# Attention with keys on the partitions: softmax sums from ones beside V, and X made transposed

**Profiler page.** The page is one execution under the profiler, slowest core; times in us unless marked ns, Lnnn a source line. Parts: engine busy times, 40 slices in busy tenths (PEclk is TensorE's granted clock), DMA queues, the critical chain, the costliest instruction groups (busy, mean ns, idle before and its releaser), DMA issues.

```text
span 1040.0 us, 16595 instructions
## 1 busy us (share of the span) xinstructions
PE 948.7 (91%) x5500; PEld 820.4 (79%) x5501; DVE 460.6 (44%) x958; ACT 386.2 (37%) x678; POOL 318.8 (31%) x213
## 2 busy tenths in 40 slices
PE   6999999999999899999999995299999999999970
PEld 6898988989988788888888784188888888888860
DVE  4887867778878322322332324352222222222234
ACT  3555645555555433444343434022222222222210
POOL 1112022021121122221331151570062356764745
PEclk9999989999999999999999997599999999999995
DMA  4334333253249400000110015781191679987748
GB/s 120 94 80 119 99 95 85 72 140 94 78 118 263 115 1 1 1 1 1 41 41 1 1 61 196 241 291 40 40 344 60 213 245 359 309 276 260 255 135 269
DMA packets 95889, 136.59 MB, mean 131 GB/s; under 512 B 30832, under 2 KB 52848, under 8 KB 95856
## 3 DMA queue, kind: packets, MB, share of 16 engines
q1 hardware_dynamic: 69424, 71.14, 22.8%
q0 software_dynamic: 18368, 50.34, 15.3%
q10 hardware_dynamic: 8064, 14.68, 4.1%
HBM read 103.11 MB, written 26.74 MB: 125 GB/s over the span
## 4 chain that ended last, share of the span: by engine, by line
PE 77%; DVE 6%; DMA 6%; POOL 4%; issue 3%; ACT 1%; SPq 1%; POOLq 0%; DVEq 0%; ACTq 0%
PE ps_scores L1344 13%; PE ps_o L1368 13%; PE ps_o L1165 9%; DMA qk_raw<-in_k_dram 5%; PE ps_scores L1145 5%; PE ps_scores L1237 4%; PE ps_scores L1239 4%; PE ps_scores L1238 4%; PE ps_scores L1353 2%; PE ps_a L1153 2%; PE ps_prep L1104 2%; PE ps_a L1224 2%; PE ps_a L1226 2%; PE ps_a L1225 2%; PE ps_b L1153 2%
## 5 line engine op out<-in xcount | busy, mean ns | idle before, releaser
L495 POOL TENSOR_TENSOR w_lo<-w_raw,w_hi 128x2048 fp32r<-128x2048 f32 (+1 forms) x44 | 168.0, 3825 | 345.5 <-DMA w_raw<-in_moe_w_out_dram 263.8
L1165 PEld LDWEIGHTS ps_o<-v_in,probs_T 128*128 128x128 f32 x1152 | 138.5, 194 | 16.6 <-DVE probs_T L833 11.3
L1165 PE MATMUL ps_o<-v_in,probs_T 128*128 128x64 f32 x1152 | 144.6, 276 | 3.4 <-DVE probs_T L833 2.2
L516 POOL TENSOR_TENSOR h_gate<-h_quad,h_over 128x512 f32<-128x512 f32 x48 | 61.8, 1288 | 218.7 <-ACT h_quad L676 218.7
L1031 DVE TENSOR_SCALAR h_relu<-ps_scores 128x512 f32<-128x512 f32 x27 | 18.7, 691 | 235.2 <-PE ps_scores L1344 235.2
L636 ACT ACTIVATE probs<-ps_scores,row_bias,row_scale 128x768 f32<-128x768 f32 x96 | 95.7, 997 | 5.8 <-DVE row_bias L828 5.3
L823 DVE TENSOR_REDUCE row_max<-ps_scores 128x1 f32<-128x768 f32 x96 | 91.4, 952 | 12.8 <-PE ps_scores L1145 11.3
L899 DVE TENSOR_TENSOR gT_lo<-h_gate,gT_hi 128x512 fp32r<-128x512 f32 x48 | 33.2, 693 | 129.7 <-ACT gT_hi L679 129.7
L1368 PE MATMUL ps_o<-w_hi,h_T_hi 128*128 x216 | 87.2, 404 | 0.0
L1344 PE MATMUL ps_scores<-w_hi,x_T_hi 128*128 x216 | 84.9, 393 | 1.5 <-DVE x_T_lo L1026 1.5
L1344 PE MATMUL ps_scores<-w_lo,x_T_hi 128*128 x216 | 84.7, 392 | 0.0
(11 more groups left out here) (204 smaller groups left out, 1824.7 us busy)
## 6 DMA issues: line engine op xcount, KB each, us to landing
w_raw<-in_moe_w_dram SPq DMA_DIRECT2D x32, 1024.0 KB, 7.0
w_hi<-in_moe_w_dram POOLq DMA_DIRECT2D x28, 1024.0 KB, 8.0
done_dram<-zero_row SPq DMA_DIRECT2D x1, 7936.0 KB, 31.3
x_rows<-rows_dram ACTq DMA_DIRECT2D x29, 256.0 KB, 5.0
done_dram<-y_rows ACTq DMA_DIRECT2D x27, 256.0 KB, 3.0
w_hi<-in_moe_w_in_dram POOLq DMA_DIRECT2D x8, 512.0 KB, 4.5
w_hi<-in_moe_w_out_dram POOLq DMA_DIRECT2D x8, 512.0 KB, 5.2
w_raw<-in_moe_w_in_dram SPq DMA_DIRECT2D x8, 512.0 KB, 5.1
```

The lines of the kernel that those rows point to most:

```text
L495: return pool.tensor_tensor(w_lo[:, slot, bass.ds(at, n)], w_raw[:, slot, bass.ds(at, n)], w_hi[:, slot, bass.ds(at, n)].bitcast(F32), ALU ...
L516: pool.tensor_tensor(gate[:], quad[:], over[:], ALU.add).then_inc(s_gate_made, 1)
L1165: ins = pe.matmul(ps_o[:, t * D:(t + 1) * D], PT[:, j, :], V[:, u, j, :], start=(j == 0), stop=(j == QT - 1))
```

**Starting point.**

| what | us |
|---|---|
| median of 3 runs (lowest to highest) | 1051.24 (1048.24 to 1053.82) |
| span of the profiled execution, first to last instruction | 1040.0 |
| first exponential starts | 18.69 |
| last product with V ends | 345.2 |
| dense layers' first matmul starts | 347.49 |
| TensorE busy | 948.7 (91%) |
| VectorE, ScalarE, GpSimd busy | 460.6, 386.2, 318.8 |
| TensorE busy in 30 to 60 us, 60 to 100, 200 to 250, 300 to 340 | 27.90, 38.60, 47.68, 39.08 |

**Reference program.**

```python
# attention: a key counts for a query only if 6 hash bits of both agree
q_bucket = sum((q @ proj > 0) * 2**arange(6));  k_bucket = likewise
s = where(q_bucket == k_bucket, (q @ k.T) / 8, -1e9)
p = exp(s - s.max(-1));  attn = (p / (p.sum(-1) + 1e-9)) @ v      # a row without a match averages v
x = attn.transpose(0, 2, 1, 3).reshape(1536, 512)
# dense layers: w_in 512x2048, w_out 2048x512
h = x @ w_in;  g = where(h >= 1, h, where(h <= -1, 0, (h + 1)**2 / 4));  x = g @ w_out
# 8 experts (512x1024, relu, 1024x512): the best two by noisy logits, mixed by softmax
```

**Modification.**

- The exponentials are formed with keys on the partitions (128 keys x 768 queries). They go as moving operand straight into the product with V, where V (64 columns) and 64 columns of ones are the stationary operand: one accumulation gives 64 rows of output, transposed, and 64 rows of sums. The transposes of the exponentials and their evictions go.
- The row maximum has to be known before: a separate fp32r product of the high parts alone (`scores`, queries on the partitions, 8 steps ahead) gives it, and one extra contraction row (row 96 of `A`) subtracts it. That row is filled by a 32x32 transpose on VectorE and four small DMAs for each head.
- The bits product has the projection as stationary and all 768 rows as moving operand; masks are read from it, with 12 partitions, without transposes.
- For each head, ScalarE evicts output and sums, one DMA turns the sums into columns, VectorE inverts, two DMAs (by way of device memory) spread the inverses over 64 partitions, and GpSimd normalizes (`normalize`) into X, which is thereby transposed already: the transposes of X go.
- GpSimd alternates pieces of weights with `normalize`. Two of eight pieces of `w_out` are loaded during attention, six after it. Loops are unrolled.

```diff
+        A = mem("op_a", [P, 3, 2 * QT, P], F32R)
+        VS = mem("v_sums", [P, 2, QT, 2 * D], F32)
+        Pf = mem("probs", [P, 3, S + 2], F32)
...
         @block.tensor
...
+            def raw_T(h):
...
                 for j in range(QT):
+                    ins = pe.transpose(ps_ab[:, j * P:(j + 1) * P], R[:, j, :], ident[:])
...
+            def bits(h, x):
...
+                at, end = ((0, BANK), (BANK, S))[x]
+                pe.matmul(ps_ab[0:KS, at:end], projx[:, :], TB[:, h % 2, :, :].rearrange("p j t -> p (j t)")[:, at:end],
+                          start=True, stop=True).then_inc(s_bits_ready, 1)
...
+            def scores(s):
...
+                wait(pe, s_max_made, s)
+                for at, end in ((0, BANK), (BANK, S)):
+                    ins = pe.matmul(ps_s[:, at:end], A[0:KS, h % 3, t, :], half_op(A, h, KS, 1)[:, at:end],
                                     start=True, stop=True)
...
-            def mask_T(n, c, ps=ps_p):
...
+            def scores_T(g):
+
+                n, c = divmod(g, QT)
                 if c == 0:
...
+                    pe.wait_ge(s_shift_in, 64 * (n + 1))
+                    pe.wait_ge(dup[n % 2], 16 * (n // 2 + 1))
+                    pe.wait_ge(s_lo_made, 2 * (n + 1))
+                wait(pe, s_exp_done, g)
+                for op, rows in ((A, KT), (Bo, P)):
+                    for at, end in ((0, BANK), (BANK, S)):
+                        ins = pe.matmul(ps_st[:, at:end], op[0:rows, n % (3 if op is A else 2), QT + c, :],
+                                        half_op(op, n, rows, 0)[:, at:end], start=(op is A), stop=(op is Bo))
...
-            def probs_T(g, b):
-                wait(pe, s_exp_done, g + 1)
-                for ps, j0 in ((ps_a, 0), (ps_b, HALF)):
-                    for j in range(HALF):
-                        ins = pe.transpose(ps[:, j * P:(j + 1) * P], Pr[:, b, (j0 + j) * P:(j0 + j + 1) * P], ident[:])
...
+            def values(g):
+
+                n, c = divmod(g, QT)
+                pe.wait_ge(s_exp_done, g + 1)
...
+                for at, end in ((0, BANK), (BANK, S + 2)):
+                    ins = pe.matmul(ps_po[:, at:end], VS[:, n % 2, c, :], Pf[:, g % 3, at:end],
+                                    start=(c == 0), stop=(c == QT - 1))
...
+            for g in range(FIRST_STEP, STEPS + 1):
+                if 0 <= g + 1 < STEPS:
+                    scores_T(g + 1)
+                if 0 <= g + 8 < STEPS:
+                    scores(g + 8)
+                if 0 <= g - 1 < STEPS:
+                    values(g - 1)
+                if (h := due(g, 15)) is not None:
+                    raw_T(h)
+                if (h := due(g, 13)) is not None:
+                    bits(h, 0)
+                if (h := due(g, 12)) is not None:
+                    bits(h, 1)
...
         @block.gpsimd
...
+            for n in range(HEADS - 1):
+                if n < HALF0 + LATE:
+                    wait(pool, s_xt_made, n)
+                    first_weights(n)
+                    pool.wait_ge(s_win_split, min(n + 1, HALF0))
+                    wait(pool, s_wout_split, n + 1 - HALF0)
+                normalize(n)
...
         @block.sync
...
+            def load_shift(h):
+                sp.wait_ge(s_shift_turned, h + 1)
+                for c in range(P // 32):
+                    sp.dma_start(A[SHIFT:SHIFT + 1, h % 3, 0:QT, 32 * c:32 * (c + 1)].bitcast(F32),
+                                 msT[32 * c:32 * c + QT, :]).then_inc(s_shift_in, 16)
...
+            def load_weights(i):
+                if i < HALF0:
+                    wait(sp, s_win_split, i)
+                    sp.dma_start(w_raw[:, 0, i * PIECE:(i + 1) * PIECE], win_piece(i)).then_inc(s_win_in, 16)
...
+            for g in range(FIRST_STEP + 1, STEPS + 1):
...
+                if (h := due(g, 2)) is not None:
+                    load_shift(h)
+                if (n := due(g, -7)) is not None:
+                    sums_to_columns(n)
+                if (n := due(g, -9)) is not None:
+                    store_rr(n)
+                if (n := due(g, -10)) is not None:
+                    spread_rr(n)
+                if (n := due(g, -2)) is not None and n < HALF0 + LATE:
+                    load_weights(n)
...
         @block.scalar
...
+            def exp(g):
+                act.wait_ge(s_st_done, g + 1)
+                if g >= 3:
+                    act.wait_ge(s_pv_done, g - 2)
...
+                act.activation(Pf[:, g % 3, 0:S], ps_st, ACT.Exp, scale=EXP_SCALE).then_inc(s_exp_done, 1)
```

More of the change, by code:

```diff
@@ L41, in build_program @@
     FC = FE // P
-    KD = D + 2 * NBITS
-    SCALE = float(D) ** -0.5
+    KS = D + 2 * NBITS
+    SHIFT = 96
+    KT = SHIFT + 1
+    STEPS = HEADS * QT
+    EXP_SCALE = float(D) ** -0.5 / SHRINK
+    UNMATCHED = -0.5
+    NO_SUM = 5e8
+    GUARD = 1e-9
     TOK = B * S
@@ L49, in build_program @@
     SLOT = W1N + W2N
-    XCOLS = QT * D
-    HALF = QT // 2
-    MW = D + 2 * NBITS
+    LATE = 2
     SB_B = S - BANK
-    assert KC * FF == SLOT and NF * DM == SLOT and CH == 4 and 2 * HALF == QT and HEADS % 2 == 0
+    assert KC * FF == SLOT and NF * DM == SLOT and CH == 4 and HEADS % 2 == 0
+    assert S == QT * P and KS <= SHIFT
     q_d = q.rearrange("b h (p j) d -> (b h) p j d", j=QT)
@@ L340, in build_program, with due, o_rows, sum_row @@
         END_T = (ps_p, ps_b, ps_a, ps_p)
-        RAW0 = (ps_a, ps_b)
-        RAW1 = (ps_s[:, 2 * BANK:3 * BANK], ps_s[:, 3 * BANK:])
-        OP0 = (ps_a, ps_b)
         block = ctx.enter_context(nc.Block())
[L347 to L360, removed]
+        def due(g, ahead):
+            h, odd = divmod(g + ahead, QT)
+            return h if odd == 0 and 0 <= h < HEADS else None
+        def o_rows(n):
+            return slice(0, D) if n % 2 == 0 else slice(D, 2 * D)
+        def sum_row(n):
+            return D if n % 2 == 0 else 0
         def last_block(eng):
@@ new lines, in load_v, with copy_q_hi @@
+            def load_v(h):
+                if h < 2:
+                    sp.wait_ge(s_operands_set, 1)
+                else:
+                    sp.wait_ge(s_pv_done, QT * (h - 1))
+                at = 0 if h % 2 == 0 else D
+                sp.dma_start(VS[:, h % 2, :, at:at + D], v_d[h]).then_inc(v_in[h % 2], 16)
+            def copy_q_hi(h):
+                sp.wait_ge(s_hi_made, 2 * h + 1)
+                if h >= 2:
+                    sp.wait_ge(s_st_done, QT * (h - 1))
+                sp.dma_start(Bo[0:D, h % 2, 0:QT, :].bitcast(F32), A[0:D, h % 3, 0:QT, :].bitcast(F32)).then_inc(dup[h % 2], 16)
@@ new lines, in load_out_weights @@
+            def load_out_weights(i):
+                sp.dma_start(w_raw[:, 1, i * PIECE:(i + 1) * PIECE].rearrange("p (f n) -> p f n", n=DM),
+                             wout_piece(i)).then_inc(late_raw[i], 16)
+            load_raw(0)
+            sp.wait_ge(s_projz_made, 1)
+            for x in range(2):
+                sp.dma_start(projx[D:2 * D, x * NBITS:(x + 1) * NBITS], proj).then_inc(s_proj_in, 16)
+                sp.dma_start(projx[0:D, D + x * NBITS:D + (x + 1) * NBITS], proj).then_inc(s_proj_in, 16)
@@ L409, in _ @@
                 sp.dma_start(noise_s[:, b * QT:(b + 1) * QT, :], noise_d[b]).then_inc(s_small_in, 16)
[L411 to L427, removed]
+            for g in range(FIRST_STEP + 1, STEPS + 1):
+                if (h := due(g, 20)) is not None:
+                    load_raw(h)
+                if (h := due(g, 7)) is not None:
+                    copy_q_hi(h)
+                if (h := due(g, 5)) is not None:
+                    load_v(h)
+                if (h := due(g, 2)) is not None:
[8 more added lines that the diff above has]
+                    load_weights(n)
+            sp.wait_ge(s_pv_done, STEPS)
+            for i in range(LATE, HALF0):
+                load_out_weights(i)
+            sums_to_columns(HEADS - 1)
+            store_rr(HEADS - 1)
+            spread_rr(HEADS - 1)
             sp.dma_start(done_dram.rearrange("(p b) (c d) -> p (b c) d", p=P, d=P),
@@ L507, in _ @@
-            pool.wait_ge(v_in[1], 16)
-            with pool.Fori(0, HEADS // 2) as i:
-                first_weights(i)
+                if i < HALF0:
+                    pool.dma_start(w_hi[:, 0, i * PIECE:(i + 1) * PIECE], win_piece(i)).then_inc(s_win_hi, 16)
+                    pool.wait_ge(s_win_hi, 16 * (i + 1))
+                    pool.wait_ge(s_win_in, 16 * (i + 1))
+                    rest(0, i * PIECE, PIECE).then_inc(s_win_split, 1)
+                else:
+                    out_weights_hi(i - HALF0)
+                    out_weights_lo(i - HALF0)
@@ new lines, in out_weights_hi, with out_weights_lo, normalize @@
+            def out_weights_hi(i):
+                pool.dma_start(w_hi[:, 1, i * PIECE:(i + 1) * PIECE].rearrange("p (f n) -> p f n", n=DM),
+                               wout_piece(i)).then_inc(late_hi[i], 16)
+            def out_weights_lo(i):
+                pool.wait_ge(late_hi[i], 16)
```

(169 more changed lines are left out.)

429 lines of the change are left out of this document (163 added, 266 removed).

**Effect.** New time over old: 1.0358, so slower.

The change made the kernel slower: 1086.43 us (1080.88 to 1087.48, 4 runs) against 1050.16 us (1048.24 to 1053.82, 4 runs) for the kernel before, a ratio of 1.0358 with a 95% interval of 1.0309 to 1.0407. The profiled execution spans 1084.4 us against 1040.0.

| stage | before, us | after, us | difference |
|---|---|---|---|
| first exponential starts | 18.69 | 35.72 | +17.0 |
| from there to the dense layers' first matmul | 328.8 | 343.6 | +14.8 |
| dense layers, to the experts' first matmul | 321.7 | 334.4 | +12.7 |
| experts, to the end | 370.9 | 370.7 | -0.2 |

What follows compares the result with a forecast made beforehand. TensorE was taken to bound attention. From 1051 us, 55 came off for attention ending sooner, 10 were added for the queue loop and 6 came off for the dense layers: 1000 us, 960 to 1040 in 8 of 10 cases.

Steps and rivals of the forecast that it cites:

- The bound and the price of TensorE's own work: Attention: TensorE bounds it, busy 93% to 98%; new score sets take 1.17 us a step, the product with V about 1.32.
- 250 to 271 were forecast: Attention's 96 steps: 271 us in all, perhaps 250 if the passes run faster than the transposes did.
- The way to a slower end that was named: Attention: a wide fp32 pass costs twice a transpose, a step 4.4 us, the kernel about 1145 us; slower had chance 0.11.
- 96 steps of 2.8 us: Attention: score sets, product with V and 0.33 us of added preparation make 2.8 us a step, 271 us in all.
- 10 us added for the queue: First eight heads of attention: SyncE's wait for the split, ahead of row shifts and inverses, costs some 10 us.
- the loop of split, inverses, normalize and weight load: GpSimd and SyncE's queue in attention: may come to 17 or 18 us a head for the first eight heads.
- this ring: GpSimd's split and normalizing with SyncE's queue, each waiting for the other: forecast at 17 or 18 us a head.
- The start: Before the first exponential: a whole head's maxima must come first, so about 30 us instead of 19.
- The dense layers were forecast 6 us shorter: Dense layers, after attention: they lose three rounds of transposes, about 6 us.

**Why the prediction was wrong.**

The main cause of the slower time: TensorE, with less work than before, stands idle in attention because what it waits for comes late through SyncE's single in-order queue. Two things are late. One is the row shift, the row of maxima that the product of the scores subtracts and that four small DMAs bring in for each head. The other is the inverses of the sums, which stand in the queue behind SyncE's wait until GpSimd has split a piece of weights. With the row shift sent two steps sooner and this wait removed, and nothing else of the change undone, the kernel took 1020.8 us, 0.972 of the kernel before, where the full change took 1.036 of it. Up to the dense layers TensorE's idle time fell from 76.7 to 33.9 us and its busy time from 302.6 to 281.8.

- The bound and the price of TensorE's own work were about right. The prediction said that TensorE bounds attention and that a step falls from 3.4 to 2.5 us, 2.8 with its share of the preparation. Measured: 2.26 us for an undisturbed step without preparation (three score sets 1.16 us, product with V 1.10). With the two causes removed, a head whose steps hold preparation took 17.8 us, 2.97 us a step with its small waits, and one without 15.9, 2.65 a step; from the first exponential to the dense layers that kernel took 279.5 us, where 250 to 271 were forecast. The way to a slower end that was named, wide fp32 passes at twice the price of a transpose, did not happen: four wide passes, 1540 columns, take 1.10 us, 0.71 ns a column against at most 0.86.
- The step that failed is the one from TensorE's work to the stage's time: 96 steps of 2.8 us were summed as if TensorE always found its operands, with 10 us added for the queue. The prediction named the row shift among what stands in SyncE's queue, but had no term for its own time. Its chain, last maximum, 32x32 transpose, four DMAs in SyncE's queue, must fit into the two steps (about 5 us) before its use. With SyncE's wait out, it took 4.0 us from the transpose to TensorE's next start with nothing before it in the queue, 5.8 us with two raw loads (of Q and K for a later head) before it, and TensorE waited 46.8 us for it in 16 heads. The trace before had no such DMA, but it had the price of small ones: two loads of 1.5 KB took 0.65 and 0.60 us to issue and 2.4 us to land.
- The queue was seen but mis-sized. The prediction put the loop of split, inverses, normalize and weight load at 17 to 18 us a head and its cost at some 10 us. It is 22.7 us: `normalize` takes 7 us (1.8, 2.9 and 2.0 us and gaps), the weight load and its split 7.4, and 8.4 us pass from the split to the landing of the spread inverses, with the raw loads and the row shift issued in between. That part was still 8.0 us (109.77 to 117.76) with the row shift sent sooner, so taking the shift out of the loop did not shorten it. Taking out SyncE's wait, which breaks this ring, brought the ratio from 1.036 to 1.021 on its own, and the time from 1049.2 to 1020.8 us where the shift was early already.
- Idle time cost more than its length. In the changed kernel the granted clock (the share of the full clock that TensorE was given) was 0.88 and 0.85 from 100 to 200 us, and after a wait of 4.46 us the product with V took 2.77 us instead of 1.46. With SyncE's wait out, the idle time fell only from 76.7 to 70.2 us, but the busy time fell by 15.9 us as well. How long TensorE waited does not decide it: after waits of 2.97 us (172.34 and 240.86 us) the product took 2.77 us too, after one of 2.95 us (77.53 us) 1.46. The Trainium skill says in "TensorE: Matmul & The Clock Gate", Part 1, that a gate halves the clock by how busy the engine has been of late; the trace agrees on the two levels (2.77 against 1.46 us), and does not show which of two equal waits brings the lower one.
- The start was sized roughly right: first exponential at 35.7 us, forecast about 30, before 18.7. The kernel with both causes removed took 1020.8 us and not 1000: its first exponential came 6 us later than forecast, and its dense layers, 334.2 us, were some 18 us longer.
- The dense layers were forecast 6 us shorter and came out 12.7 us longer. Two things show in the runs. GpSimd, busy with the fifteenth head's normalize and with issuing six late weight loads, makes the first gate (the activation between the two layers) late, a wait of 6.9 us; with a shorter normalize this wait was 2.4 us, and the stage took 322.4 us, 325.0 with SyncE's wait out as well. And while GpSimd splits the late pieces, VectorE's subtraction stretches from 0.69 to 2.2 us; without those splits the stage took 329.0 us instead of 334.4 in a single run, though TensorE's waits for the subtractions fell only from 16.0 to 13.8 us. How the two gains add was not tried. The Trainium skill says in "SBUF — State Buffer", "Who interferes with whom", that a VectorE instruction with two SBUF inputs contends with a GpSimd instruction that reads SBUF; the trace agrees (0.69 us alone, 2.2 beside a split).

What stays open: why the lower clock came more often in the changed kernel than with SyncE's wait out, where the waits were about as long; why the kernels with only the wait removed and with only the shift sent sooner spent 377.2 and 376.7 us in the experts, where the others spent 369.6 to 371.0 on the same code (both have one wait of 4.2 us for VectorE there that the others lack); and how much of the wait of 16 us for the row maxima, which the early shift cut only to 10.7 with SyncE's wait out, could still be taken.

**What to carry to other kernels.**

A step that gets cheaper on the bounding engine is worth that much only if every operand of it arrives in the new, shorter period; before summing, list each small transfer with its start, its place in its queue and its landing, and compare that with the steps between its making and its use. A queue that issues DMAs in order turns one wait for a slow engine into a wait for everything behind it: keep waits that only order weight loads out of the queue that feeds the inner loop. When one wait is removed and the time falls by less than was hoped, look for the next one in the same chain before giving up the theory; here the two together were worth 0.064 of the ratio (1.036 to 0.972), SyncE's wait alone 0.015 and the early shift alone 0.035.

**What the runs showed of the hardware.**

- Four DMAs of 0.8 KB each took 2.95 us to issue one after the other, about 0.74 us each (2.95 / 4), so issuing the four cost more than twice a step's product with V (1.10 us).
- Small transfers are not short: the store of 3 KB of inverses landed in 2.1 us and the one of 3 KB of sums in 2.3 us (medians of 16), against 4.3 us for half a megabyte of weights. The store's median was 1.4 us with SyncE's wait out and 3.8 with the shift sent sooner and the wait kept.
- On GpSimd, a comparison and a multiplication by a column on 64x768 took 2.88 us, a multiplication of two such tensors 1.81 us.
- VectorE's instruction that forms the row shift, 128x6, took 0.17 us (median of 16) in the changed kernel, but 1.28 us at 141.75 us, where it ended with GpSimd's split of 128x1024; with SyncE's wait out it took up to 2.24 us.
